# Attention and mixers on one core: a new order of the steps ahead of the first pair of heads

**Trace summary.** One profiled execution on the slowest core, in us unless ns is written; L12 is line 12 of the kernel. 1 busy time (PEld: TensorE's weight loads), 2 busy tenths in 40 slices (PEclk: granted clock), 3 DMA queues, 4 the chain that ended last, 5 costly groups with the idle time before them and its releaser, 6 DMA issues.

```text
span 760.4 us, 12500 instructions
## 1 busy us (share of the span) xinstructions
PE 749.3 (99%) x4187; PEld 676.4 (89%) x4187; DVE 554.8 (73%) x865; ACT 386.8 (51%) x702; POOL 266.2 (35%) x278
## 2 busy tenths in 40 slices
PE   8989999999999999999999999999999999999998
PEld 7979999999999898988898889988988989889986
DVE  4789999999999777666777555556955556975554
ACT  4687888888888655343353222344440354423410
POOL 1351332233577522311565212235461244423000
PEclk9999999999999999999999999999999999999999
DMA  9735354444534013422111022111211111341002
GB/s 310 179 106 147 97 126 104 115 118 102 128 91 123 1 57 114 144 83 76 55 56 56 29 68 71 56 56 56 83 29 56 55 57 56 100 150 56 28 29 83
DMA packets 64043, 66.65 MB, mean 88 GB/s; under 512 B 6400, under 2 KB 53824, under 8 KB 64000
## 3 DMA queue, kind: packets, MB, share of 16 engines
q1 hardware_dynamic: 63856, 66.05, 30.4%
q10 hardware_dynamic: 144, 0.03, 0.0%
HBM read 42.27 MB, written 4.72 MB: 62 GB/s over the span
## 4 chain that ended last, share of the span: by engine, by line
PE 92%; DVE 3%; SPq 1%; ACT 1%; DMA 1%; issue 1%; POOL 0%; ACTq 0%
PE bank L1257 30%; PE bank L1235 25%; PE back L781 7%; PE front L677 4%; PE back L799 4%; PE back L801 4%; PE front L680 4%; PE bank L1161 2%; PE bank L1176 2%; PE front L701 2%; PE bank L1207 2%; PE back L739 1%; PE bank L1187 1%; PE back L810 1%; SPq L285 1%; PE bank L1130 1%
## 5 line engine op out<-in xcount | busy, mean ns | idle before, releaser
L1397 ACT ACTIVATE qT_hi<-h 128x768 fp32r<-128x768 f32 x52 | 44.0, 846 | 221.9 <-DVE h L1594 168.7
L1257 PE MATMUL bank<-w_hi,kT_hi 128*128 128x512 f32 x336 | 133.2, 396 | 0.0
L1257 PE MATMUL bank<-w_lo,qT_hi 128*128 128x512 f32 x336 | 132.6, 395 | 0.0
L1257 PE MATMUL bank<-w_hi,qT_hi 128*128 128x512 f32 x336 | 131.5, 391 | 0.1
L1235 PE MATMUL bank<-bc_lo,a_hi 128*128 128x384 f32 x364 | 122.5, 337 | 0.0
L1235 PE MATMUL bank<-bc_hi,a_hi 128*128 128x384 f32 x364 | 122.4, 336 | 0.0
L1235 PE MATMUL bank<-bc_hi,a_lo 128*128 128x384 f32 x364 | 121.8, 335 | 0.0
L1594 DVE TENSOR_TENSOR h<-bank,h 128x384 f32<-128x384 f32 x130 | 69.6, 551 | 53.1 <-PE bank L1235 53.0
L1069 POOL TENSOR_TENSOR a_raw<-a_raw 128x256 f32<-128x256 f32 x26 | 24.6, 945 | 237.2 <-DMA a_raw<-in_moe_w_ch_dram 237.2
L1582 DVE SCALAR_TENSOR_TENSOR kT_hi<-h,qT_hi 128x768 fp32r<-128x768 f32 x52 | 65.4, 1259 | 54.2 <-ACT qT_hi L1397 54.1
L632 DVE TENSOR_TENSOR pT_lo<-back,pT_hi 128x384 fp32r<-128x384 f32 x192 | 97.9, 551 | 5.5 <-ACT pT_hi L531 2.6
(11 more groups left out here) (166 smaller groups left out, 1400.3 us busy)
## 6 DMA issues: line engine op xcount, KB each, us to landing
a_raw<-in_moe_w_ch_dram SPq DMA_DIRECT2D x56, 256.0 KB, 3.2
w_raw<-in_moe_w_ch_dram SPq DMA_DIRECT2D x56, 256.0 KB, 2.7
Q<-qT_hi SPq DMA_DIRECT2D x64, 96.0 KB, 2.2
K<-kT_hi SPq DMA_DIRECT2D x64, 96.0 KB, 2.2
q_raw<-in_q_dram SPq DMA_DIRECT2D x8, 384.0 KB, 5.4
k_raw<-in_k_dram SPq DMA_DIRECT2D x8, 384.0 KB, 6.7
Q<-qT_lo SPq DMA_DIRECT2D x32, 96.0 KB, 2.1
K<-kT_lo SPq DMA_DIRECT2D x32, 96.0 KB, 2.1
```

Source lines behind the costliest of these rows:

```text
L1257: last = nc.tensor.matmul(acc[k][:, :], y[hs_at(n)][:, e, k * P:(k + 1) * P], w[n % 2][:, e, :], start=(start and i == 0), stop=(stop and ...
L1397: nc.scalar.activation(hs_hi[0][:, e, :], h[:, e, :], ACT.Relu).then_inc(hs_hi_made, 1)
```

**Timings so far.**

| what | value |
| --- | --- |
| time, median of 3 runs | 762.73 us (762.28 to 763.36) |
| the profiled execution's own time | 762.38 us |
| its span | 760.4 us |
| PE busy | 749.3 us (99%) |
| DVE, ACT, POOL busy | 73%, 51%, 35% |
| granted TensorE clock | 1.00 throughout |
| PE busy of 5 us, from 25, 30, 35, 40, 45, 50, 55 us on | 4.46, 4.82, 5.00, 4.29, 3.59, 4.51, 5.00 us |
| the steps of the diff (up to the first pair's body) | about 0.7 to 43.9 us |
| ScalarE's copy of the second small mask (L488, 32x768) | starts at 31.50 us, takes 0.80 us |
| first scores on TensorE | 40.83 us |

**Task.**

```python
q_n = q / (norm(q) + 1e-6); k_n = ...; c_n = centroids / (norm(centroids) + 1e-6)
q_assign = argmax(einsum('bhsd,hcd->bhsc', q_n, c_n), axis=-1)      # B=2, H=8, S=768, D=64, C=16
k_assign = argmax(einsum('bhsd,hcd->bhsc', k_n, c_n), axis=-1)
mask = q_assign[:, :, :, None] == k_assign[:, :, None, :]
scores = where(mask, (q @ k.T) / sqrt(D), -1e9)
attn = softmax(scores) @ v
# then _moe_ref (rank-32 token mix, 512-2048-512 channel mix) and _moe2_ref (256 and 1536 wide)
```

**Change tried.** The centroid block is transposed and split right after the first T step on TensorE, ScalarE and VectorE. The similarities use two fixed banks (the upper half of `front`) instead of alternating halves. The scores of tile 0 stand ahead of the last T step, and their maximum ahead of that step's residual; the exponential of tile 0 stands at the place of BACK 2. BACK 2 moves from behind the first similarities of round 3 to behind the second, into `back[1]`, and BEST, EQ and FIRST of round 2 move with it. SyncE issues the small mask transfers of the first pair ahead of eight rows of the second head.

```diff
@@ -220,35 +220,39 @@
         sims = [[("SA", i, 0), ("SB", i, 0), ("SA", i, 1), ("SB", i, 1)] for i in range(LAST + 1)]
         T_order = [step for pair in pairs_T for step in pair]
         sim_order = [step for four in sims for step in four]
-        pe_steps = T_order[0:2] + [("CENT", 0, 0)]
+        pe_steps = T_order[0:1] + [("CENT", 0, 0)] + T_order[1:2]
         for n in range(len(T_order) - 2):
             pe_steps += [T_order[n + 2], sim_order[n]]
-            if n > 0 and n % 4 == 0:
+            if n in (4, 8):
                 pe_steps += [("BACK", n // 4 - 1, 0)]
         for u in range(2):
             pe_steps.insert(pe_steps.index(sim_order[9 + u]) + 1, ("OHQ", 0, u))
-        pe_steps += [sims[LAST][2], ("OH", 0, 0), sims[LAST][3], ("OH", 0, 1), ("S", 0, 0), ("S", 1, 0), ("BACK", LAST, 0)]
+        pe_steps.insert(pe_steps.index(T_order[-1]), ("S", 0, 0))
+        pe_steps += [("BACK", LAST - 1, 0), sims[LAST][2], ("OH", 0, 0), sims[LAST][3], ("OH", 0, 1), ("S", 1, 0),
+                     ("BACK", LAST, 0)]
         T_place = {step: n + 1 for n, step in enumerate(T_order)}
         in_front = ("T", 0, 1)
-        back_steps = [step for step in pe_steps if step[0] in ("T", "OHQ", "OH") and step != in_front]
+        back_steps = [step for step in pe_steps if step != in_front and (
+            step[0] in ("T", "OHQ", "OH") or step == ("BACK", LAST - 1, 0))]
         place = {step: back[n % 2] for n, step in enumerate(back_steps)}
-        place[in_front] = front[:, 2 * BANK:4 * BANK]
-        assert place["OH", 0, 0] is back[1]
-
-        def sim_place(i, u):
-
-            at = BANK * (2 * (i % 2) + u)
+        place[in_front] = front[:, 0:2 * BANK]
+        assert place["OH", 0, 1] is back[1] and place[T_order[-2]] is back[1]
+
+        def sim_place(u):
+
+            at = BANK * (2 + u)
             return front[:, at:at + GW]
 
         def sim_back(i):
 
-            return front[:, 2 * BANK * (i % 2):2 * BANK * (i % 2) + 2 * BANK] if i < LAST else back[1][:, :]
-
-        dve_steps = T_order[0:2] + [("CENT", 0, 0)] + T_order[2:7]
-        for i in range(LAST):
+            return front[:, 0:2 * BANK] if i < LAST - 1 else back[1][:, :]
+
+        dve_steps = T_order[0:1] + [("CENT", 0, 0)] + T_order[1:7]
+        for i in range(LAST - 1):
             low = T_order[4 * i + 7:4 * i + 11]
             dve_steps += [("BEST", i, 0), ("EQ", i, 0)] + low[0:2] + [("FIRST", i, 0)] + low[2:4]
-        dve_steps += [("MAX", 0, 0), ("MAX", 1, 0), ("BEST", LAST, 0), ("EQ", LAST, 0)]
+        dve_steps += [("MAX", 0, 0), T_order[-1], ("BEST", LAST - 1, 0), ("EQ", LAST - 1, 0), ("FIRST", LAST - 1, 0),
+                      ("MAX", 1, 0), ("BEST", LAST, 0), ("EQ", LAST, 0)]
 
         OH_PIECES = 4
         OH_COPIES = 2 + OH_PIECES
@@ -261,7 +265,7 @@
             for j in range(2):
                 own, at = slice(D * j, D * j + D), 4 * C * j
                 yield (c_blk[own, w, :, :].rearrange("p r (s y) -> p r s y", s=4)[:, :, :, at:at + C],
-                       front[own, 0:P].rearrange("p (r s c) -> p r s c", s=4, c=C))
+                       front[own, 2 * BANK:2 * BANK + P].rearrange("p (r s c) -> p r s c", s=4, c=C))
 
         def centroids_of(w, head):
 
@@ -309,15 +313,18 @@
                 if at >= PAIRS:
                     for row in range(2 * (at - PAIRS), 2 * (at - PAIRS) + 2):
                         head_row(0, row // 12, row % 12)
-            for row in range(2 * PAIRS, 24):
+            for row in range(2 * PAIRS, 16):
                 head_row(0, row // 12, row % 12)
-            head_v(0, 0)
-            head_v(0, 1)
             for u in range(2):
                 sp.wait_ge(ohq_copied, u + 1)
                 for j in range(2):
                     sp.dma_start((Q2, K2)[u][j][D:D + C, :].rearrange("p (n c) -> p n c", n=GT).bitcast(F32),
                                  ohq[u][j * C:(j + 1) * C, :, :]).then_inc(head_in[j], 16)
+                if u == 0:
+                    head_v(0, 0)
+            for row in range(16, 24):
+                head_row(0, row // 12, row % 12)
+            head_v(0, 1)
             for u in range(2):
                 store_onehots(0, u, u + 1)
             sp.dma_start(U_raw[:, :, :], U.rearrange("(p t) r -> p t r", t=NT)).then_inc(uv_in, 16)
@@ -502,7 +509,7 @@
                 elif kind == "SB":
                     act.wait_ge(sim_mm, 2 * i + u + 1)
                     wait(act, sim_tr, i - 1)
-                    nc.scalar.activation(simT[i % 2][u], sim_place(i, u),
+                    nc.scalar.activation(simT[i % 2][u], sim_place(u),
                                          ACT.Copy).then_inc(sim_copied, 1)
                 elif kind == "OHQ":
                     act.wait_ge(ohq_tr, u + 1)
@@ -511,6 +518,8 @@
                 elif kind == "OH":
                     act.wait_ge(oh_tr, u + 1)
                     mask_rows(u, ohT[u], place[kind, i, u][:, 0:S]).then_inc(oh_copied, 1)
+                elif (kind, i) == ("BACK", LAST - 1):
+                    exp(0, 0)
 
             def onehot_piece(m):
 
@@ -519,8 +528,6 @@
                 if half == 0:
                     act.wait_ge(oh_stored[0], 32)
                 mask_rows(u, ohT[u][:, half * GW:(half + 1) * GW], av_bank).then_inc(oh_copied, 1)
-
-            exp(0, 0)
 
             def body(g, first_pair, last_pair):
                 def high(t, half):
@@ -685,20 +692,20 @@
                 if kind == "CENT":
 
                     pe.wait_ge(c_norm, 2)
-                    nc.tensor.transpose(front[:, 0:P], c_n[:, :], ident[:, :]).then_inc(c_tr, 1)
+                    nc.tensor.transpose(front[:, 2 * BANK:2 * BANK + P], c_n[:, :], ident[:, :]).then_inc(c_tr, 1)
                     continue
                 if kind in ("SA", "SB"):
 
                     pe.wait_ge(prep_lo, T_place["T", 2 * i + (kind == "SB"), u])
                     if kind == "SA":
-                        if u == 0:
-                            if i == 0:
-                                pe.wait_ge(c_ready, 5)
-                            wait(pe, oh_eq, i - 1)
+                        if i == 0 and u == 0:
+                            pe.wait_ge(c_ready, 5)
+                        if i > 0:
+                            pe.wait_ge(sim_copied, 2 * (i - 1) + u + 1)
                     for n in (0, 1) if kind == "SA" else (2, 3):
                         g, cols = 2 * i + n // 2, slice(GW * (n % 2), GW * (n % 2) + GW)
                         for m, (w, y) in enumerate(((0, hi), (0, lo), (1, hi))):
-                            last = nc.tensor.matmul(sim_place(i, u), centroids_of(w, 2 * g % H + n % 2), y[u][:, g, cols],
+                            last = nc.tensor.matmul(sim_place(u), centroids_of(w, 2 * g % H + n % 2), y[u][:, g, cols],
                                                     start=(n == 0 and m == 0), stop=(n == 3 and m == 2))
                     if kind == "SB":
                         last.then_inc(sim_mm, 1)
@@ -706,15 +713,19 @@
                 if kind == "S":
 
                     if i == 0:
-                        pe.wait_ge(oh_eq, LAST)
+                        pe.wait_ge(oh_eq, LAST - 1)
                     else:
                         pe.wait_ge(sim_copied, 2 * (LAST + 1))
                     scores(0, i)
                     continue
                 if kind == "BACK":
 
-                    if i == LAST:
-                        pe.wait_ge(oh_copied, 1)
+                    if i == 1:
+                        pe.wait_ge(oh_eq, 1)
+                    elif i == LAST - 1:
+                        pe.wait_ge(prep_lo, T_place[T_order[-2]])
+                    elif i == LAST:
+                        pe.wait_ge(oh_copied, 2)
                     for n in range(2):
                         pe.wait_ge(sim_copied, 2 * i + n + 1)
                         for m in range(HT):
@@ -729,6 +740,8 @@
                     before, at, which = back_steps[back_steps.index((kind, i, u)) - 2]
                     if before == "T":
                         pe.wait_ge(prep_lo, T_place[before, at, which])
+                    elif before == "BACK":
+                        pe.wait_ge(oh_eq, at + 1)
                     else:
                         pe.wait_ge(ohq_copied if before == "OHQ" else oh_copied, which + 1)
                 if kind == "T":
@@ -769,7 +782,7 @@
                             onehot_piece(2 * n - 9)
                     elif kind == "T":
                         if first_pair and n == 0:
-                            pe.wait_ge(oh_copied, 2)
+                            pe.wait_ge(oh_copied, 1)
                         if first_pair and n == 1:
                             pe.wait_ge(oh_eq, LAST + 1)
                         pe.wait_ge(exp_done, g * TPP + n + 1)
```

**Outcome.** Change in run time: +0.27%.

| | before | after |
| --- | --- | --- |
| median | 762.60 us (762.06 to 763.36, 7 runs) | 764.86 us (762.83 to 766.08, 7 runs) |
| ratio, 95% interval | | 1.0027 (1.0015 to 1.0039) |
| the profiled execution's own time, its span | 762.38, 760.4 us | 762.83, 760.9 us |
| mean granted TensorE clock over the span, of the 7 executions | not listed | 0.995 to 0.998 |

The changed kernel is 0.27% slower, about 2.1 us, above the upper end of the predicted range. The profiled execution is the fastest of the seven, so its trace shows only 0.5 us of the loss (span 760.9 against 760.4 us).

The account below looks back on a forecast made before the run. TensorE, busy 99% of the span, was taken as the bound, with gains only from its early gaps. 1.0 us gained less about 0.9 given back left 0.1 to 0.6, taken as 0.3: 762.4 us, range 761.2 to 763.5.

Parts of the forecast that it names:

- 1.0 us gained early: Before the first similarities: centroid block ahead of the second tile's residual starts them about 1.0 us earlier, held until about 34 us.
- about 0.9 us given back: In the tail: third compare ends about 39.3, VectorE idles some 1.8 us, last GpSimd product still starts near 45.5 us.
- the first sentence of the argument: Over the span: TensorE is 99% busy, so gains come from gaps in the first 70 us and must survive the last-ending waits.
- The way to slower that was named: First scores near 34.1 us: a mask transfer landing 1.5 us later pushes the tail, 764.0 us; over 0.2% slower: chance 0.07.
- The transfer of the second pair's masks: At the second pair of heads: hanging from the last product, it lands at 67.49 us, exactly when TensorE turns there.

**Why the prediction was wrong: the order was read rightly, TensorE's clock was left out.**

The prediction was 762.4 us, no change to speak of, from 1.0 us gained early and about 0.9 us given back. The measured time was 764.86 us, a ratio of 1.0027 (1.0015 to 1.0039); in a second session it was 764.10 us, 1.0014 (1.0003 to 1.0025).

**The main cause is a fall of TensorE's clock that comes with a longer wait.** The new order puts TensorE's work earlier while the steps of VectorE and GpSimd that it waits for come no earlier. Its wait for the residual before the second half of tile 2's transposed probabilities grew from 1.04 to 1.64 us, that before tile 1's from 0.35 to 0.78 us, and its busy time from 45 to 50 us fell from 3.59 to 2.57 us. Right behind the longer wait the granted clock fell to the half level, 1.2 GHz, for 3.4 us, and the work up to the first scores of the second pair of heads took 18.53 instead of 17.74 us: 0.8 us for one fall.

That the clock costs the time is shown by filling the waits. With 18 transposes of no use in the two waits, and nothing else changed, the kernel took 0.9997 of the time before, and that stretch took 17.70 us. With the same filling and GpSimd's value split moved behind the last masks it took 762.56 us, where the changed kernel took 764.10 us on the same chip; the value split moved alone left the clock falling and took 1.0004. One longer gap put into the kernel before took 1.0035, and 1.0010 with the gap filled, on one chip: 1.2 us between the medians, 1.1 us between the traces.

The step that failed is the first sentence of the argument: it asked only which wait ends last, and took an idle TensorE as free time. The sum had no term for the clock. The Trainium skill, TensorE: Matmul & The Clock Gate, section "HAM oscillation — how this bites in real kernels", tells of a kernel whose clock falls in its waits and whose next products run cold. The traces here agree in kind, with 0.50 granted from 49.85 to 53.25 us; but its waits are for transfers of about 3 to 5 us, and here the clock fell with single waits of 1.0 to 1.9 us.

**The early centroid block was sized about right in one trace, but its gain is not steady; that is the second step that failed.** Forecast was 1.0 us, holding until about 34 us. One trace of the changed kernel shows 1.29 us (8.38 instead of 9.67 us), another shows none by 28.9 us: there the six transposes of the first key tile took 1.54 us instead of 0.82, the length of the half level, on the path that the early block had made critical. Alone, the block gave ratios of 0.9983 and 0.9991, that is 1.3 and 0.7 us.

**The part given back was right.** Forecast was 0.9 us, from the third compare ending at 39.3, a VectorE idle of 1.8 us, and the last product starting near 45.5. The trace has the compare ending at 39.05, an idle of 1.94 us, and the product at 45.38. From the first similarities to the last reduction of the masks it took 37.78 us before (9.67 to 47.45) and 38.82 us after (8.38 to 47.20): 1.04 us. The times agree: in one session the changed kernel with its waits filled (0.9997) stands 0.14%, 1.1 us, above the early block alone (0.9983).

**The sum, read from two traces at the first scores of the second pair.** In the fastest execution it is 1.3 us gained early, 1.0 us given back and 0.8 us for the clock, 0.5 us lost: 68.07 against 67.53 us. In the other the early gain is gone, 1.0 us is given back and the clock held, 1.1 us lost: 68.64 us. An execution with both, a slow start and a fall, would lose about 1.9 us; this is an estimate from the two traces, and no trace shows such an execution of the changed kernel. The medians lost 2.3 us in the first session (764.86 against 762.60 us) and 0.9 us in the second (764.10 against 763.23 us). With the tail's order put back and the rest of the change kept, the kernel took 0.9989 of the time before.

**The way to slower that was named did not happen.** A late transfer of the small masks was to hold up the first scores. They ran at 33.82 us with no wait, and SyncE's order alone made no difference (1.0001).

**The transfer of the second pair's masks is a second limit close behind**, as was read from its landing at 67.49 us against the products at 67.53. With the tail's order put back the first scores of that pair waited 0.81 us for it, in an execution in which one issue on SyncE ahead of it took 1.77 us instead of 0.60; with the value split moved and the waits filled they waited 0.5 us.

**What stays open.** Moving GpSimd's value split behind the last masks cut the wait to 1.01 us, less than the kernel before has, and yet the mean clock was low in 7 of 12 executions. Which pattern of work makes the clock fall is not settled by the length of one wait. Nor was it seen why the first session's executions of the changed kernel lost over 1 us more than the second's. Some of them have a mean clock of 0.995, which is more than one fall of 3.4 us makes, but of these there is no trace. And of the second session's 12 executions the 8 with a low mean clock were only 0.5 us longer than the other 4, so the clock behind the waits is not all of the loss; how often the start is slow is not known.

**What to carry to other kernels.**

When a change runs TensorE further ahead of the engines it waits for, its idle time gathers in fewer and longer waits; where these lie in a stretch that VectorE or ScalarE limits, look at the granted clock and at the length of the products behind the wait before calling that idle time free. If the wait can't be removed, products into a free bank that nobody reads are a cheap test of what the clock costs. Measure the parts of a change one by one: here one part gave 0.7 to 1.3 us, and the reordered tail hid it.

**What the runs showed of the hardware that was not expected.**

- The granted clock fell from 1.00 to 0.50 at single waits of 1.64 us (the changed kernel), 1.89 us (the longer gap) and 1.01 us (the value split moved), and not at 1.04 us (before) or, in another execution of the changed kernel, 1.61 us. The fall began 0.3 us behind the first of these waits and inside the other two, and lasted 3.4 us each time. The same kernel does both: 8 of 12 executions had a low mean clock.
- Transposes of the identity into a bank that nobody reads were enough to hold the clock: with 3 and 16 of them in the two gaps of the kernel with one longer gap the granted clock stayed at 1.00, where it had been 0.66 on average from 50 to 55 us.
- In the first 10 us the granted clock and the length of the products disagree. The clock reads 1.00, while the six transposes of one tile take 1.54 us in one execution and 0.82 us in another of the same kernel. The length of equal products is the sign to go by.
